# A fused attention and two-mixture kernel: the relu's tiles and attention's small tiles are allocated directly behind the staging buffer

## What was changed

`h_hi`, `h_lo`, `v_sb`, `p_sb`, `pt_sb` and `table` are allocated right behind `stage`; the fifteen short tiles (`ident` to `windowed`, 2,636 bytes by their sizes) then follow `table` instead of preceding `h_hi`. No instruction is added, removed or reordered. By the sizes, `h_hi` starts 131,072 bytes behind `x_hi` after the change, and 2,636 bytes further (or a little more, where short tiles are padded) before it.

```diff
         stage = sb("stage", [P, KC, FF])
+        h_hi = sb("h_hi", [P, FC, BLOCK], F32R)
+        h_lo = sb("h_lo", [P, FC, BLOCK], F32R)
+
+
+        v_sb = [sb(f"v_sb{i}", [P, 2, HALF * P]) for i in range(2)]
+        p_sb = [sb(f"p_sb{i}", [P, 2, WINDOW]) for i in range(2)]
+        pt_sb = [sb(f"pt_sb{i}", [P, 2, 2, P]) for i in range(2)]
+        table = sb("table", [P, HEADS, 2 * FIRST])
         ident = sb("ident", [P, P])
         ones = sb("ones", [P, P])
         wg = sb("wg", [P, KC, E1])
@@ ...
-        h_hi = sb("h_hi", [P, FC, BLOCK], F32R)
-        h_lo = sb("h_lo", [P, FC, BLOCK], F32R)
-
-
-        v_sb = [sb(f"v_sb{i}", [P, 2, HALF * P]) for i in range(2)]
-        p_sb = [sb(f"p_sb{i}", [P, 2, WINDOW]) for i in range(2)]
-        pt_sb = [sb(f"pt_sb{i}", [P, 2, 2, P]) for i in range(2)]
-        table = sb("table", [P, HEADS, 2 * FIRST])
         neg_max = sb("neg_max", [P, 2, 2])
         sums = sb("sums", [P, 2, 2])
```

## What the kernel has to compute

```python
scores = scale * np.matmul(q, k.transpose(0, 1, 3, 2)) + bias   # 2 x 8 heads, 768 tokens, 64 wide
scores = np.where(is_global | is_local, scores, -1e9)
a = softmax(scores)
x = (a @ v)                                    # -> 1536 tokens x 512
# first mixture, 8 experts; P is a normalised gate (8 rounds of row and column sums)
for e in range(8):
    h = np.maximum(x @ w1[e], 0.0)             # 512 -> 1024
    out += P[:, e:e + 1] * (h @ w2[e])         # 1024 -> 512
# second mixture, 4 experts, on that output, with weights p from domain_probs
for e in range(4):
    h = np.maximum(x @ w1[e], 0.0)
    out += p[:, e:e + 1] * (h @ w2[e])
```

## Baseline

| | |
|---|---|
| Time, median of 3 runs | 1743.55 us (1741.39 to 1744.86) |
| Profiled execution, span | 1739.1 us |
| PE busy | 1716.3 us, 99% of the span, 7895 matmuls |
| PE weight loads busy | 1392.3 us (80%) |
| DVE, ACT, POOL busy | 475.2 us (27%), 362.6 us (21%), 282.4 us (16%) |
| Chain that ended last | PE 97%, DVE 1% |
| `y_ps` matmuls, lines 864, 865, 866 | 3 x 1152; 397, 396, 395 ns each |
| `h_ps` matmuls, lines 864, 865, 866 | 3 x 1184; 387, 384, 384 ns each (two shapes) |

### Profiler output for the unedited kernel

How to read it: one execution, slowest core, us unless ns; L and a number is a source line. 1 busy time by engine, 2 the same in 40 slices (tenths; PEclk the granted TensorE clock), 3 DMA queues, 4 the chain that set the end, 5 groups by cost and what they waited for, 6 DMA issues and landing times.

```text
span 1739.1 us, 19844 instructions
## 1 busy us (share of the span) xinstructions
PE 1716.3 (99%) x7895; PEld 1392.3 (80%) x7895; DVE 475.2 (27%) x996; ACT 362.6 (21%) x691; POOL 282.4 (16%) x167
## 2 busy tenths in 40 slices
PE   7999989999999999999999999999999999999999
PEld 5887767888888888888888888888888888888887
DVE  7777453222111111111111111222111111111111
ACT  4655311111111111112112112112112102112110
POOL 3334122012013003004004004003003102102100
PEclk8999999999999999999999999999999999999999
DMA  5433211002002003003003003002002101101000
GB/s 168 133 119 118 83 49 50 1 14 83 0 5 91 0 0 96 0 0 96 0 0 96 0 0 97 1 1 73 25 0 60 38 1 49 48 0 48 24 24 24
DMA packets 42740, 74.68 MB, mean 43 GB/s; under 512 B 5824, under 2 KB 18112, under 8 KB 42688
## 3 DMA queue, kind: packets, MB, share of 16 engines
q1 hardware_dynamic: 41600, 71.88, 13.0%
q10 hardware_dynamic: 1088, 2.10, 0.4%
HBM read 70.82 MB, written 3.15 MB: 43 GB/s over the span
## 4 chain that ended last, share of the span: by engine, by line
PE 97%; DVE 1%; issue 0%; DMA 0%; SPq 0%; ACT 0%; DVEq 0%
PE y_ps L864 15%; PE y_ps L865 15%; PE y_ps L866 15%; PE h_ps L864 15%; PE h_ps L866 15%; PE h_ps L865 15%; PE x_ps L600 2%; PE pt_ps L583 1%; PE s_ps L569 1%; PE s_ps L266 1%; PE s_ps L1043 0%; DMA q_sb<-q_tiles 0%; DVE acc L495 0%; DVE sums L489 0%; DVE p_sb L480 0%
## 5 line engine op out<-in xcount | busy, mean ns | idle before, releaser
L864 PE MATMUL h_ps<-x_hi,w_hi 128*128 128x512 f32 (+1 forms) x1184 | 458.1, 387 | 3.3 <-issue 3.3
L864 PE MATMUL y_ps<-w_hi,h_hi 128*128 128x512 f32 x1152 | 457.9, 397 | 0.0
L865 PE MATMUL y_ps<-w_lo,h_hi 128*128 128x512 f32 x1152 | 456.0, 396 | 0.0
L866 PE MATMUL y_ps<-w_hi,h_lo 128*128 128x512 f32 x1152 | 455.6, 395 | 0.0
L866 PE MATMUL h_ps<-x_hi,w_lo 128*128 128x512 f32 (+1 forms) x1184 | 454.5, 384 | 0.0
L865 PE MATMUL h_ps<-x_lo,w_hi 128*128 128x512 f32 (+1 forms) x1184 | 454.1, 384 | 0.0
L945 ACT ACTIVATE h_hi<-h_ps 128x512 fp32r<-128x512 f32 (+1 forms) x296 | 173.4, 586 | 1255.4 <-PE h_ps L866 1255.4
L859 POOL TENSOR_TENSOR w_lo<-stage,w_hi 128x1024 fp32r<-128x1024 f32 x96 | 229.2, 2404 | 1249.0 <-ACT w_hi L846 1248.8
L969 DVE SCALAR_TENSOR_TENSOR h_lo<-h_ps,h_hi 128x512 fp32r<-128x512 f32 (+1 forms) x296 | 200.3, 677 | 573.9 <-ACT h_hi L945 573.6
L864 PEld LDWEIGHTS h_ps<-x_hi,w_hi 128*128 128x128 f32 x1184 | 222.7, 188 | 46.6 <-issue 3.4
L866 PEld LDWEIGHTS y_ps<-w_hi,h_lo 128*128 128x128 f32 x1152 | 216.5, 188 | 53.0
(11 more groups left out here) (112 smaller groups left out, 496.3 us busy)
## 6 DMA issues: line engine op xcount, KB each, us to landing
stage<-moe_w SPq DMA_DIRECT2D x92, 512.0 KB, 3.9
v_sb<-v_windows SPq DMA_DIRECT2D x24, 256.0 KB, 3.3
k_raw<-k_twice SPq DMA_DIRECT2D x24, 256.0 KB, 2.7
k_sb<-k_windows SPq DMA_DIRECT2D x12, 256.0 KB, 2.8
q_raw<-q_twice SPq DMA_DIRECT2D x24, 128.0 KB, 3.0
result<-acc SPq DMA_DIRECT2D x12, 256.0 KB, 2.0
stage<-moe_w ACTq DMA_DIRECT2D x4, 512.0 KB, 4.8
q_sb<-q_tiles SPq DMA_DIRECT2D x24, 64.0 KB, 3.4
```

Source lines behind the costliest of these rows:

```text
L864: pe.matmul(dst, w_hi, m_hi, start=first, stop=False)
L865: pe.matmul(dst, w_hi, m_lo, start=False, stop=False)
L866: return pe.matmul(dst, w_lo, m_hi, start=False, stop=last)
```

## Timing with the edit

The kernel now needs 1.2% less time.

The changed kernel takes 1722.29 us (median of 4 runs, 1720.94 to 1722.75) beside 1744.2 us before (4 runs); 21.9 us faster. The ratio is 0.9878, with a 95% interval of 0.9866 to 0.9889, 1.2% faster. The forecast was 1720.5 us.

The account below looks back on a forecast made before the run. The prediction took TensorE to bound the kernel, so only the matmuls' pace counts. 3 x 1152 y matmuls x 6.7 ns = 23 us less, 1743.5 - 23 = 1720.5 us, with a range of 1716 to 1744 us.

Parts of the forecast that it names:

- The step that TensorE bounds the kernel and only the matmuls' pace counts: From 400 to 1700 us TensorE is busy without a gap; a faster ScalarE or VectorE would bring nothing there.
- The size, 6.7 ns on each of 3 x 1152 y matmuls, 23 us: Expert y matmuls, 233.3 ns each against 226.6 for h, would lose 6.7 ns each: 23 us less.
- A saving of under 2 us in attention: Attention's loads of v_sb may save under 2 us more; left out of the sum.
- The reason, that the 6.7 ns are the price of a weight load from a row that isn't aligned: In y, stationary h_hi or h_lo lie at no round address; aligned like w1, they would save 6.7 ns a matmul.
- The matmuls of the gate's logits as a second witness for alignment: Eight logits matmuls, moving x but with stationary wg_parts among the short tiles, take 232.5 ns each, nearly y's pace.
- The rival that everything behind the staging buffer is slow by its region: Tiles behind stage are slow by region, not alignment; nothing changes, 1743 us; chance of within 0.2%: 0.25.
- The rival for a slower kernel: In the h stages, writes of h_hi collide with TensorE's reads: 3,400 matmuls x 6.7 ns, 1766 us; chance of slower 0.08.

## Review

### Why the prediction was right, and where its reason was wrong

**The main cause.** In the output matmuls (y) the rows of h are the stationary operand and those of w2 the moving one. In the kernel before they started 224 bytes apart, counted modulo 256; after the change they start a multiple of 256 apart. That takes a y matmul from 233.3 to 226.7 ns: a block of 96 from 22.40 to 21.76 us, 23.0 us over the 36 blocks, of which 21.9 us are seen in the time (1744.2 to 1722.3 us; the forecast was 1720.5). It is shown from both sides: with 32 unused bytes ahead of h in the old kernel, and nothing else, the time was 1723.0 us (before 1743.8); with h alone 32 bytes further in the new kernel it was 1743.8 us again (one run, and its trace has the 233.2 ns); with all operands 32 bytes further together it was 1722.3 us.

**The step that TensorE bounds the kernel and only the matmuls' pace counts: right.** In both kernels it is busy from 400 to 1700 us without a gap, at a granted clock of 1.00.

**The size, 6.7 ns on each of 3 x 1152 y matmuls, 23 us: right.** It was the difference in pace between y and the hidden-layer matmuls (h: stationary w1, moving x), which have the same shape, and y became exactly as quick as h. A saving of under 2 us in attention was held possible and left out of the sum. None is seen: in the profiled executions the changed kernel was 1.9 us behind at 100 us, inside the spread of the start-up (the kernels profiled here reach the same matmul, the 551st, between 96.4 and 99.7 us).

**The reason, that the 6.7 ns are the price of a weight load from a row that isn't aligned: this step failed.** A row's own place didn't matter at the shifts tried. With x, w1, w2 and h all 32 bytes off, each kind of matmul kept 226.7 ns. With w1 and w2 32 bytes further and h 128, the y matmuls were slow (234.4 ns) although h stood at a multiple of 128; the moving w2 had been shifted away from it. What counts is the distance between the stationary and the moving rows. That the time came out as forecast was luck of the layout: x_hi, w1 and w2 stood at multiples of 16,384 bytes from each other, so that "at a round address" and "at the same place modulo 256 as the other operand" were the same thing there. The trace of before couldn't tell them apart.

**The matmuls of the gate's logits as a second witness for alignment: weak.** Before the change eight of them took 1.86 us, 232.5 ns each, and this was put down to their stationary tile, which stands among the short tiles. It stands 128, 192, 0 and 64 bytes modulo 256 from the moving x for the four chunks of depth, before and after the change alike, and the same eight took 1.86 us in both kernels. So they couldn't tell alignment from distance either. Moreover, the twelve y matmuls just ahead of them took 230.8 ns each in the changed kernel, with their own operands a multiple of 256 apart. So the pace of such a short group isn't told by its own two operands alone.

**The rival that everything behind the staging buffer is slow by its region: refuted.** With 32 unused bytes ahead of h and the tiles in their old order the time was 1723.0 us.

**The rival for a slower kernel, that h at the same offset as w1 and x makes ScalarE's and VectorE's writes collide with TensorE's reads: not seen.** The h blocks took 21.76 us in the changed kernel and 21.77 us before, and the same offset modulo 256 is the quick case.

Paces by the distance between stationary and moving rows, modulo 256, each from one block of 96 (the other uninterrupted blocks of the same run behind 300 us lie within 0.3 ns of it):

| Distance | Kind, kernel | ns a matmul |
|---|---|---|
| 0 | h, y after; y with 32 bytes ahead of h; h, y with all shifted by 32 | 226.7 |
| 0 | y with w2 and h shifted by 192 | 227.1 (226.8 from the seventh on) |
| 32 | y with h shifted by 32; h with w1 shifted by 32 | 233.2 |
| 64 | y with h shifted by 64 | 233.3 |
| 96 | y with w2 shifted by 32, h by 128 | 234.4 |
| 128 | h with w1 shifted by 128 | 232.3 |
| 224 | y before | 233.3 |

The Trainium skill, page "SBUF — State Buffer", section "Who interferes with whom", gives TensorE two SBUF read ports, one for the moving operand and one for weight loads, independent of each other, and has the port pair that VectorE and GpSimd share as the only cause of contention. Here the measurement differs: with the same instructions, TensorE's pace moved by 2.9% (226.7 to 233.3 ns) with the distance between its own two operands. By the rule of that page the runs with shifted tiles would all have taken the same time. They took 1722 to 1768 us.

What stays open is the mechanism. The records give a weight load 188 ns in both kernels, so they don't show where in the load or in the stream the 6.7 ns pass; that the two reads meet somewhere is only argued, from the fact that neither place matters alone. Other types, shapes and ratios of the two reads weren't tried.

### What to carry to other kernels

Where matmuls run back to back, each with a new weight load, compare the paces of kinds with the same shape from their starts in the timeline; a steady difference of 3% with no wait in it can be placement. Then try putting the rows of the stationary and of the moving operand a multiple of 256 bytes apart (here, for float32r matmuls of 128x128 by 512, one unused 32-byte tile did it, for 1.2% of the kernel), and keep small tiles behind the large ones, so that a new one doesn't shift an operand away from its partner. A cause read from one trace can fit a neighbouring cause as well: before building on "aligned", move both things and see if it still holds.

### What the runs showed of the hardware that was not expected

- The pace of float32r matmuls of 128x128 by 512, each with its own weight load, depends on the distance of the stationary from the moving rows in SBUF: 226.7 ns at multiples of 256 bytes, 232.3 ns at 128, 233.2 to 234.4 ns at 32, 64, 96 and 224. A multiple of 256 that isn't one of 512 is enough (2,816 bytes, 226.7 ns).
- The absolute place of either didn't matter: shifts of 32 and 192 bytes made in common left 226.7 and 227.1 ns (226.8 ns from the seventh matmul of the block on).
- Behind a group of another kind that is slow, a kind whose own operands are a multiple of 256 bytes apart starts slowly: twelve y matmuls behind eight displaced logits matmuls took 230.8 ns each, and the first six of a y block behind a block of displaced h matmuls 231.7 ns, against 226.7 ns in the long blocks. Whether the displacement of the group ahead is the reason wasn't tested.
- Where both kinds of matmul were displaced the losses added up: 1768.1 us, 46 us above the 1722.3 us of the changed kernel.
